# A spectral transform feeding two expert layers: where VectorE folds the next batch, and where TensorE's counts stand

## The chip, the cores and the metric

The program runs on one core of a Trainium2 chip. A core has TensorE (PE in the profile, with its weight load PEld), VectorE (DVE), ScalarE (ACT), GpSimd (POOL) and SyncE (SP); all of them work on their own instruction streams and meet at semaphores. The metric is device time of one execution in microseconds (us), the median of three runs. Beside those runs stands one profiled execution, from which all rows below are taken; they count from the start of its span.

## The reference

Eight batches of 3072 x 256 numbers go through a Fourier transform over both axes, of which the real part is kept. The 24576 rows that come out go through two layers of eight experts, each row to the one expert with the largest logit.

```python
X = np.fft.fft(x, axis=1)
X = np.fft.fft(X, axis=2)
x = X.real.astype(np.float32).reshape(B * S, D)
...
logits = x @ w_gate
expert_idx = np.argmax(logits, axis=1)
...
for e in range(E):
    mask = expert_idx == e
    h = np.maximum(x[mask] @ w1[e], 0.0)
    out[mask] = gate_w[mask, None] * (h @ w2[e])
```

The second layer does the same, with normalised rows, expert embeddings and a temperature in the place of `w_gate`.

## The kernel before

`fft_phase` comes first and `moe_phase` follows twice. The Fourier phase takes one batch after the other, and each engine has a program of its own for a batch; the order of the calls in `batch(...)` is the order on that engine. Nothing reorders them. What one batch goes through:

- SyncE loads `x` of the next batches in two halves (`next_x`, 1.5 MB each), half h as soon as folds 2h and 2h+1 of the batch ahead have read the buffer.
- **Folds** (`fold(b, i)`, i = 0 to 7, VectorE, L741, L746 and L751): each adds or subtracts two tiles of 128 x 1536 float32, all in SBUF. Folds 0 to 3 read `x`, 4 to 6 go on to the even half of the folded input, 7 to the odd half. In `batch(b)` they are called through `ahead(i)` and work for batch b+1.
- **Units** 0 to 7 (TensorE, L1028): two for each of four spectra, even and odd part. `even_n` (ScalarE) copies the even part out of PSUM, and `spectrum(b, 0..3)` (VectorE, L765 to L771) joins both.
- **Tiles** (TensorE, L1041 and L1042): the transform over the second axis, with the gate's logits as 8 more columns, 12 tiles a batch in pairs: 0, 2 and 4 in the batch itself (`now`), 6, 8 and 10 in the next one (`before`). `both_signs` (ScalarE, L551) copies each out to `ab`; two PSUM buffers alternate, so a tile waits for the copy of the tile two back.
- **Routing** (VectorE) of batch b-1 while batch b is on: `largest` (L878) and `route_first` (L886 to L830, one-hot of the best expert, counts per partition), then `counts` on TensorE (L1066, L1067: sums over partitions), then `route_b` (L842 to L873), which ends with the semaphore `dest_ok`: the destination of each row is known. `exps` (ScalarE, L584) stands between.
- **Rows**: `build_rows` (ScalarE, L527 to L532) writes the 256 columns and two extra ones of a tile pair into a ring of 8 slots (`rowbuf`), as soon as the slot's last scatters have landed (`slot_free`). Called as `rows_1` for c = 0 to 7 of batch b-1 and as `rows_2` for c = 8 to 11 of batch b-2.
- **Scatters** (GpSimd, L489): 24 indirect DMAs a batch, each writes 128 rows to the places that `dest` in SBUF names. GpSimd starts batch b after `dest_ok`, and each pair after its rows are built.
- Weights of the first layer are split into two float16 parts on the way (`prep`): expert 0 of the list in batch 1, expert 1 in batch 7, the others behind the last batch, where SyncE loads weights, TensorE extends them (L1052, L1059), ScalarE scales (`w_hi`, L579) and VectorE subtracts (`weight_low`, L795). An expert's load waits for an earlier expert's `weight_low`, and for the room that the batches leave.

Batches 2 to 5 run in a loop of two batches a turn; 0, 1, 6 and 7 are written out.

Of the kernel before, what the change touches and what calls it, by code (L numbers as in the profile page):

```python
# [263 lines left out]
def fft_phase(nc, a, rows0, rows1, w1_parts, w2_parts, k, st, sem):  # L264
# [124 lines left out]
    with block as block:  # L389
# [119 lines left out]
        def _(act):  # L509
# [37 lines left out]
            def both_signs(b, par, i):  # L547

                for t in (i, i + 1):
                    act.wait_ge(sm["d_done"], NT * b + t + 1)  # L550
                    s.activation(ab[:, par, t], d_out[:, t % 2], ACT.Identity,  # L551
                                 bias=at(g0[:, t], b)).then_inc(sm["ab_done"], 1)

            def w_squares(i, q):

                act.wait_ge(*w_in(i, q))
                if i >= 2:
                    act.wait_ge(sm["w_all"], i - 1)

                if PREP[i] == 0:  # L560
                    act.wait_ge(sm["fold"], 8 * (B - 1) + 4)
                elif PREP[i] < 3:
                    act.wait_ge(sm["fold"], 8 * B)
                elif PREP[i] < 6:
                    act.wait_ge(sm["s_done"], 8 * B)
                if i == E - 1:
                    act.wait_ge(sm["w_lo"], 2 * i)
                dst = part(i, q)[:, 0, 0:KC * F].bitcast(BF16)
                src = staged(i)[q][:, 0:w_cols[q]]
                if q:  # L570
                    dst = dst.rearrange("p (c d) -> p c d", c=FC)
                    src = src.rearrange("p (c d) -> p c d", c=FC)[:, :, 0:D]
                s.activation(dst, src, ACT.Square, accum_out=wsum[:, i % 2, q:q + 1]).then_inc(sm["w_sumsq"], 1)
# [12 lines left out]
            def batch(b, par, prev=2, prep=None):  # L586
                def rows_2(c):
                    if prev == 2:
                        build_rows(b - 2, par, c, c + 1)

                def rows_1(c0, c1):
                    if prev:
                        build_rows(b - 1, 1 - par, c0, c1)

                def before(i):
                    if prev:
                        both_signs(b - 1, 1 - par, i)

                even_n(b, 0)
                before(6)  # L600
                even_n(b, 1)
                before(8)
                rows_2(8)
                rows_2(9)
                before(10)
                rows_2(10)
                rows_2(11)
                if prep is not None:
                    w_squares(prep, 0)
                even_n(b, 2)  # L610
                if prep is not None:
                    w_squares(prep, 1)
                if prev:
                    exps(b - 1)
                else:
                    act.wait_ge(sm["init"], INIT_G0)
                both_signs(b, par, 0)
                rows_1(0, 2)
                even_n(b, 3)
                both_signs(b, par, 2)  # L620
                rows_1(2, 4)
                both_signs(b, par, 4)
                if prep is not None:
                    w_hi(prep, 0)
                rows_1(4, 6)
                if prep is not None:
                    w_hi(prep, 1)
                rows_1(6, 8)
# [41 lines left out]
        def _(dve):  # L670
# [41 lines left out]
            def feature_0(q):  # L712

                dve.wait_ge(sm["initpe"], 2 + q)
                n = KO if q else KE
                ev, od = rowbuf[0:B, 12:14, :].rearrange("p t c -> p (t c)"), d_ps[0:B, 1]
                zcol = z0[:, 2 + q:3 + q]
                i0 = n - KO
                init.step(v.tensor_copy(ev[:, 0:n], d_ps[0:B, 0, 0:n]))
                init.step(v.scalar_tensor_tensor(g0r[:, q, 0:n], ev[:, 0:n], zcol, od[:, 0:n], ALU.add, ALU.add))  # L720
                init.step(v.scalar_tensor_tensor(g0r[:, q, n:H], ev[:, i0:i0 + H - n], zcol, od[:, i0:i0 + H - n],
                                                 ALU.add, ALU.subtract))
                if q == 0:
                    init.step(v.scalar_tensor_tensor(g0mid[0:B, :], ev[:, 0:1], zcol, od[:, 0:1], ALU.add, ALU.subtract))
                assert init.n == (INIT_F0, INIT_F1)[q]
# [170 lines left out]
            def batch(b, par, first=False, last=False, prep=None):  # L896
                opp = 1 - par

                def ahead(i):
                    if not last:  # L900
                        fold(b + 1, i)

                ahead(0)
                spectrum(b, 0)
                ahead(1)
                if first:
                    feature_0(0)
                ahead(2)
                spectrum(b, 1)
                ahead(3)  # L910
                if first:
                    feature_0(1)
                else:
                    largest(b - 1, opp)
                    route_first(b - 1, opp)
                spectrum(b, 2)
                ahead(4)
                if first:
                    feature_0_turned()
                else:  # L920
                    route_b(b - 1, T1, ids[:], opp, oob[:])
                ahead(5)
                ahead(6)
                if prep is not None:
                    weight_scales(prep)
                spectrum(b, 3)
                ahead(7)
                if prep is not None:
                    weight_low(prep, 0)
                    weight_low(prep, 1)  # L930
# [49 lines left out]
        def _(pe):  # L980
# [88 lines left out]
            def batch(b, first=False, prep=None):  # L1069

                def before(i):
                    if not first:
                        tiles(b - 1, i)

                def now(i):
                    tiles(b, i)

                unit(b, 0)
                unit(b, 1)
                before(6)  # L1080
                unit(b, 2)
                before(8)
                unit(b, 3)
                before(10)
                if first:
                    feature_0(1)
                unit(b, 4)
                if prep is not None:
                    extend(prep, 0)
                unit(b, 5)  # L1090
                if first:
                    feature_0_turned()
                else:
                    counts(b - 1)
                now(0)
                unit(b, 6)
                now(2)
                if prep is not None:
                    extend(prep, 1)
                    weight_total(prep)  # L1100
                unit(b, 7)
                now(4)
# [633 lines left out]
```

## Time and profile before

| | |
|---|---|
| median of 3 runs | 2834.62 us (2832.5 to 2835.73) |
| the profiled execution | 2831.34 us, its span 2829.4 us |
| first scatter | 87.78 us |
| Fourier phase and weights end, first expert matmul group | 466.78 us |
| the two expert layers | 466.78 to 2829.4 us |

The profile names an instruction by its line, its engine and its operation, with the tile it writes and the tiles it reads. In square brackets stands how long the engine was idle before it, and what ended that. Under a count such as x24 the instructions of a group are added up.

### The profile page before, as it was taken

To read this page: it belongs to the slowest core of one execution; us is meant where nothing else is said; L and a number is where in the kernel's file an instruction comes from. 1 tells how busy PE (TensorE), PEld (TensorE's weight loads), DVE (VectorE), ACT (ScalarE), POOL (GpSimd) and SP (SyncE) were. 2 spreads that over 40 slices of the span, in tenths; PEclk is the share of its full clock that TensorE was granted. 3 is DMA by queue.
4 is the path that set the end of the run, shared out by engine and by line. 5 is a ranking of instruction groups with operands and counts; after the bars stand their busy time and mean duration, and the time that the engine had idled before them with its cause. 6 is when DMAs were issued, how large, how long until landed. Compare 5 with 4: busy or idle time off the path is not lost. (4 is left out here: it accounts for less than half of the span.)

```text
span 2829.4 us, 79248 instructions
## 1 busy us (share of the span) xinstructions
PE 2594.8 (92%) x21956; PEld 2249.1 (79%) x21957; DVE 1625.4 (57%) x5409; ACT 1154.8 (41%) x2740; POOL 756.6 (27%) x715
## 2 busy tenths in 40 slices
PE   7877635999999999999999949999999999999997
PEld 4555435888888888888888838888888888888886
DVE  6877433777878778787778733333333333333332
ACT  1544544545544445454544413333333333333332
POOL 0688740222222222222222211111111111111111
PEclk9988856999999999999999969999999999999999
DMA  6543454122222222222221171111111111111110
GB/s 261 198 165 129 155 190 144 47 75 79 86 84 87 75 77 75 74 75 73 82 75 57 57 285 46 47 48 49 46 50 45 50 46 48 45 52 45 48 45 18
DMA packets 95434, 242.86 MB, mean 86 GB/s; under 512 B 17469, under 2 KB 35401, under 8 KB 88656
## 3 DMA queue, kind: packets, MB, share of 16 engines
q1 hardware_dynamic: 63968, 161.47, 17.5%
q0 software_dynamic: 29040, 75.94, 7.5%
q10 hardware_dynamic: 2304, 4.23, 0.4%
q14 instruction: 96, 0.79, 0.1%
q8 instruction: 26, 0.43, 0.1%
HBM read 144.14 MB, written 101.24 MB: 87 GB/s over the span
## 5 line engine op out<-in xcount | busy, mean ns | idle before, releaser
L1357 PE MATMUL m_y_ps<-wall,m_h 128*128 x9888 | 1132.9, 275 | 6.9 <-ACT m_h L1423 3.3
L1333 PE MATMUL m_h_ps<-m_xT,wall 128*128 128x256 f16 x9888 | 1117.5, 273 | 6.7 <-issue 3.4
L1357 PEld LDWEIGHTS m_y_ps<-wall,m_h 128*128 128x128 f16 x9888 | 962.0, 98 | 142.3 <-issue 13.1
L1333 PEld LDWEIGHTS m_h_ps<-m_xT,wall 128*128 x9888 | 969.2, 98 | 122.7 <-issue 7.9
L1423 ACT ACTIVATE m_h<-m_h_ps 128x512 f16<-128x512 f32 x824 | 483.7, 598 | 866.9 <-PE m_h_ps L1333 864.1
L1530 DVE SCALAR_TENSOR_TENSOR m_h<-m_h_ps,m_h 128x512 f16<-128x512 f32 x824 | 550.7, 689 | 373.9 <-ACT m_h L1423 362.0
L1706 POOL DMA_INDIRECT rows<-m_xout,m_dest x206 | 233.8, 1135 | 850.8 <-DVE m_xout L1614 817.4
L1706 POOL DMA_INDIRECT out<-m_xout,m_dest x206 | 200.3, 972 | 961.4 <-ACT m_xout L1431 928.1
L489 POOL DMA_INDIRECT rows<-rowbuf,dest x192 | 242.6, 1263 | 167.0 <-ACT rowbuf L532 115.2
L1442 ACT ACTIVATE m_sq<-m_y_ps 128x256 f32<-128x256 f32 x206 | 77.0, 379 | 355.7 <-PE m_y_ps L1357 355.7
L1431 ACT ACTIVATE m_xout<-m_y_ps,m_sc 128x256 f32<-128x256 f32 x412 | 172.3, 471 | 120.5 <-DVE m_sc L1566 109.2
L1543 DVE TENSOR_SCALAR m_sc<-m_tailB,winv 128x2 f32<-128x2 f32 x103 | 23.5, 228 | 257.0 <-PE m_y_ps L1357 257.0
L1316 PE MATMUL m_t_ps<-ident,m_xin 128*128 128x128 f32 x824 | 128.2, 279 | 36.9 <-DMA m_xin<-rows 36.9
L1513 DVE TENSOR_TENSOR m_xT<-m_t_ps,m_xT 128x512 f16<-128x512 f32 x206 | 140.3, 681 | 31.6 <-ACT m_xT L1416 31.6
L1416 ACT ACTIVATE m_xT<-m_t_ps 128x512 f16<-128x512 f32 x206 | 122.7, 595 | 39.1 <-PE m_t_ps L1316 39.1
L1028 PE MATMUL s_ps<-wall 128*128 128x385 f32 (+1 forms) x384 | 134.8, 494 | 2.6 <-DVE r8m L709 2.6
L1316 PEld LDWEIGHTS m_t_ps<-ident,m_xin 128*128 128x128 f32 x824 | 92.2, 142 | 38.6 <-DMA m_xin<-rows 37.4
L1028 PEld LDWEIGHTS s_ps<-wall 128*128 128x128 f32 x384 | 74.4, 195 | 47.4 <-DVE r8m L709 3.4
L1699 POOL TENSOR_TENSOR m_sc<-m_sc,small 128x2 f32<-128x2 f32 x103 | 77.6, 754 | 72.5 <-ACT m_sq L1442 71.3
L1052 PE MATMUL x_ps<-enT,w2t 128*128 128x8 f32 x256 | 50.3, 335 | 39.4 <-DMA w2t<-in_w_turned 39.4
L1052 PEld LDWEIGHTS x_ps<-enT,w2t 128*128 128x128 f32 x256 | 49.6, 296 | 41.4 <-DMA w2t<-in_w_turned 40.3
L1041 PE MATMUL d_ps<-dc,gt 128*128 128x274 f32 x192 | 69.1, 445 | 12.6 <-ACT ab L551 12.6
(218 smaller groups left out, 1688.3 us busy)
## 6 DMA issues: line engine op xcount, KB each, us to landing
m_xin<-rows SPq DMA_DIRECT2D x206, 258.0 KB, 2.6
wall<-in_x_fold SPq DMA_DIRECT2D x16, 1536.0 KB, 7.7
m_wf<-in_moe_w SPq DMA_DIRECT2D x32, 512.0 KB, 5.7
w_parts<-m_wparts SPq DMA_DIRECT2D x16, 1024.0 KB, 8.5
wall<-w_parts SPq DMA_DIRECT2D x16, 1024.0 KB, 14.6
wall<-in_moe_w SPq DMA_DIRECT2D x20, 512.0 KB, 6.6
w2t<-in_w_turned SPq DMA_DIRECT2D x16, 512.0 KB, 3.5
rows<-zrow ACTq DMA_DIRECT2D x16, 258.0 KB, 8.0
```

The source lines that it names most:

```text
L489: nc.gpsimd.indirect_dma_start(out=rows0, out_offset=bass.IndirectOffsetOnAxis(ap=dest[:, par, t:t + 1], axis=0), in_=rowbuf[:, 2 * slot(p ...
L1028: last = t.matmul(s_ps[2 * (cl % 2) + s][:, 0:n], folds[:, cl, c, :], ctab[cl][:, c, :], start=(i == 0), stop=(i == len(chunks) - 1))
L1052: last = t.matmul(x_ps[:, r * FC // 2 + f, :], w2t[:, c, f * P:(f + 1) * P], enT[:, c, :], start=(c == 0), stop=(c == KC - 1))
L1316: last = t.transpose(t_ps[:, c, r * P:(r + 1) * P], xin[:, par, r, c * P:(c + 1) * P], ident[:])
L1333: last = t.matmul(h_ps[:, f // 2, f % 2, :], w[:, wp, c, f * P:(f + 1) * P], xT[:, par, xp, c, :], start=(n == 0), stop=(n == 3 * KC - 1))
L1357: last = t.matmul(y_ps[:, r, 0:cols], h[:, par, hp, f, r * P:(r + 1) * P], w[:, wp, f, 0:cols], start=(n == 0), stop=(n == 3 * FC - 1))
L1416: s.activation(xT[:, par, 0], t_ps[:], ACT.Identity).then_inc(sm["x_hi"], 1)
L1423: s.activation(h[:, par, 0, 2 * i:2 * i + 2, :], h_ps[:, i], ACT.Relu).then_inc(sm["h_hi"], 1)
L1431: s.activation(xout[:, par, r, 0:D], y_ps[:, r, 0:D], ACT.Identity, scale=sc[:, 3, r:r + 1]).then_inc(sm["rows_out"], 1)
L1513: v.tensor_tensor(xT[:, par, 1], t_ps[:], xT[:, par, 0], ALU.subtract).then_inc(sm["x_lo"], 1)
L1530: v.scalar_tensor_tensor(h[:, par, 1, 2 * i:2 * i + 2, :], h_ps[:, i], 0.0, h[:, par, 0, 2 * i:2 * i + 2, :], ALU.max, ALU.subtract).then_ ...
L1706: gp.indirect_dma_start(out=dst, out_offset=bass.IndirectOffsetOnAxis(ap=dest[:, par, r:r + 1], axis=0), in_=xout[:, par, r, 0:width], in_ ...
```

## The change

On VectorE, in each batch but the first, folds 0 to 3 of the next batch stand together in front of the first spectrum, where they stood one or two at a time between the spectra; folds 4 and 5 and `largest` stand between the first and the second spectrum, fold 6 between the second spectrum and `route_first`, and no fold stands between `route_first` and the end of `route_b` any more. Fold 7 stays behind the fourth spectrum. In batch 0 the folds stand behind the first two spectra. On TensorE `counts` moves behind unit 6, so that tiles 0 and 1 and unit 6 stand ahead of it. On ScalarE the copies of tiles 0 and 1 stand ahead of `exps`, the second odd `even_n` and the copies of tiles 2 and 3 come ahead of the first two row builds, and the copies of tiles 4 and 5 ahead of the next two. No instruction is added or removed.

```diff
@@ ScalarE, batch @@
                 if prep is not None:
                     w_squares(prep, 1)
+                if not prev:
+                    act.wait_ge(sm["init"], INIT_G0)
+                both_signs(b, par, 0)
                 if prev:
                     exps(b - 1)
-                else:
-                    act.wait_ge(sm["init"], INIT_G0)
-                both_signs(b, par, 0)
-                rows_1(0, 2)
                 even_n(b, 3)
                 both_signs(b, par, 2)
+                rows_1(0, 2)
+                both_signs(b, par, 4)
                 rows_1(2, 4)
-                both_signs(b, par, 4)
@@ VectorE, batch @@
-                ahead(0)
-                spectrum(b, 0)
-                ahead(1)
                 if first:
+                    spectrum(b, 0)
                     feature_0(0)
-                ahead(2)
-                spectrum(b, 1)
-                ahead(3)
-                if first:
+                    spectrum(b, 1)
                     feature_0(1)
+                    ahead(0)
+                    ahead(1)
+                    spectrum(b, 2)
+                    feature_0_turned()
+                    for i in range(2, 7):
+                        ahead(i)
                 else:
+                    for i in range(4):
+                        ahead(i)
+                    spectrum(b, 0)
+                    ahead(4)
+                    ahead(5)
                     largest(b - 1, opp)
+                    spectrum(b, 1)
+                    ahead(6)
                     route_first(b - 1, opp)
-                spectrum(b, 2)
-                ahead(4)
-                if first:
-                    feature_0_turned()
-                else:
+                    spectrum(b, 2)
                     route_b(b - 1, T1, ids[:], opp, oob[:])
-                ahead(5)
-                ahead(6)
@@ TensorE, batch @@
                 if first:
                     feature_0_turned()
-                else:
-                    counts(b - 1)
                 now(0)
                 unit(b, 6)
+                if not first:
+                    counts(b - 1)
                 now(2)
```

How the instructions then stand is shown at three places. The first is VectorE in batch 1, from the fourth fold ahead of the first spectrum to the first operation of `route_first`; L741, L746 and L751 are folds, L765 to L771 a spectrum, L878 is `largest`. Before:

```order
L741 TENSOR_TENSOR wall<-wall 128x1536
L765 TENSOR_TENSOR gt<-evs,s_ps 128x385
L767 TENSOR_TENSOR g<-evs,s_ps 128x1
L769 TENSOR_TENSOR gt<-evs,s_ps 128x383
L741 TENSOR_TENSOR wall<-wall 128x1536 x2
L765 TENSOR_TENSOR gt<-evs,s_ps 128x385
L771 TENSOR_TENSOR gt<-s_ps,evs 128x383
L741 TENSOR_TENSOR wall<-wall 128x1536
L878 TENSOR_REDUCE r<-ab 128x6
L886 TENSOR_TENSOR rt_pos<-g,r8m 128x96
```

And in the changed kernel:

```order
L741 TENSOR_TENSOR wall<-wall 128x1536 x4
L765 TENSOR_TENSOR gt<-evs,s_ps 128x385
L767 TENSOR_TENSOR g<-evs,s_ps 128x1
L769 TENSOR_TENSOR gt<-evs,s_ps 128x383
L746 TENSOR_TENSOR wall<-wall 128x2x768 x2
L878 TENSOR_REDUCE r<-ab 128x6
L765 TENSOR_TENSOR gt<-evs,s_ps 128x385
L771 TENSOR_TENSOR gt<-s_ps,evs 128x383
L751 TENSOR_TENSOR wall<-wall 128x1536
L886 TENSOR_TENSOR rt_pos<-g,r8m 128x96
```

Four folds stood ahead of the routing, in three places; seven stand there now, in three places.

The second is TensorE in batch 1, from unit 5 on; L1028 is a unit, L1066 and L1067 are `counts`, L1041 and L1042 the tiles. Before:

```order
L1028 MATMUL s_ps<-wall 128x384 x3
L1066 MATMUL r_ps<-rt_cnt,tri 128x8
L1067 MATMUL r_ps<-rt_cnt,ones 128x8
L1041 MATMUL d_ps<-dc,gt 128x274
L1042 MATMUL d_ps<-ds,gt 128x274
L1041 MATMUL d_ps<-dc,gt 128x274
L1042 MATMUL d_ps<-ds,gt 128x274
L1028 MATMUL s_ps<-wall 128x384 x3
```

In the changed kernel, where TensorE's lines count two more:

```order
L1030 MATMUL s_ps<-wall 128x384 x3
L1043 MATMUL d_ps<-dc,gt 128x274
L1044 MATMUL d_ps<-ds,gt 128x274
L1043 MATMUL d_ps<-dc,gt 128x274
L1044 MATMUL d_ps<-ds,gt 128x274
L1030 MATMUL s_ps<-wall 128x384 x3
L1068 MATMUL r_ps<-rt_cnt,tri 128x8
L1069 MATMUL r_ps<-rt_cnt,ones 128x8
```

Two tiles and a unit have passed the two small matmuls.

The third is ScalarE in batch 1 of the changed kernel, from `exps` (L584) to the first `w_hi` (L579); L551 copies tiles, L545 is an `even_n`, L530 and L532 build rows:

```order
L584 ACTIVATE rt_df<-rt_df 128x192
L545 ACTIVATE evs<-s_ps 128x384
L551 ACTIVATE ab<-d_ps,g 128x274 x2
L527 ACTIVATE rowbuf<-tail 128x8x2
...
L551 ACTIVATE ab<-d_ps,g 128x274 x2
L530 ACTIVATE rowbuf<-ab,sAB 128x2x128
L532 ACTIVATE rowbuf<-ab,sAB 128x2x128
L530 ACTIVATE rowbuf<-ab,sAB 128x2x128
L532 ACTIVATE rowbuf<-ab,sAB 128x2x128
L579 ACTIVATE wall<-wall,wsc 128x2048
```

Before, the last pair of tile copies (tiles 4 and 5) stood right in front of L579; now the four row builds do.

## Rows read from the trace of the kernel before

**Rows 1.** The page: busy time, share of the span and instructions of each engine.

```profile
PE 2594.8 (92%) x21956; PEld 2249.1 (79%) x21957; DVE 1625.4 (57%) x5409; ACT 1154.8 (41%) x2740; POOL 756.6 (27%) x715
```

**Rows 2.** Windows by stage: length; busy and count of each engine; clock, DMA, GB/s.

```profile
129.80:281.89 152.09, 119.92 (x401) 80.05 (x400) 117.18 (x181) 71.42 (x178) 122.82 (x97) 0.88 0.43 146
...
466.78:2829.40 2362.62, 2293.39 (x20842) 2035.34 (x20842) 1332.32 (x4899) 948.62 (x2330) 511.77 (x515) 0.99 0.20 67
```

**Rows 3.** Windows, GpSimd alone, from one batch's first scatter to the next's.

```profile
87.78:129.80 42.02, 34.70 (x25) 0.88 0.59 211
129.80:167.70 37.90, 30.59 (x24) 0.86 0.49 167
281.89:312.76 30.87, 23.55 (x24) 1.00 0.40 137
```

**Rows 4.** Timeline of GpSimd: single scatters; start, length, idle before.

```profile
157.41 1.61 POOL L489 DMA_INDIRECT rows<-rowbuf,dest  x1 [0.30 <-issue]
163.16 2.44 POOL L489 DMA_INDIRECT rows<-rowbuf,dest  x1 [0.30 <-DVE ids L873]
165.91 1.49 POOL L489 DMA_INDIRECT rows<-rowbuf,dest  x1 [0.30 <-issue]
...
174.81 1.81 POOL L489 DMA_INDIRECT rows<-rowbuf,dest  x1 [0.30 <-issue]
176.92 1.36 POOL L489 DMA_INDIRECT rows<-rowbuf,dest  x1 [0.30 <-issue]
...
284.44 0.97 POOL L489 DMA_INDIRECT rows<-rowbuf,dest  x1 [0.30 <-ACT rowbuf L532]
```

**Rows 5.** Timeline of VectorE in the same stretches: folds.

```profile
163.00 1.76 DVE L746 TENSOR_TENSOR wall<-wall 128x1536 f32<-128x1536 f32 x1
164.79 1.76 DVE L751 TENSOR_TENSOR wall<-wall 128x1536 f32<-128x1536 f32 x1
...
174.02 3.42 DVE L741 TENSOR_TENSOR wall<-wall 128x1536 f32<-128x1536 f32 x2
```

**Rows 6.** Timeline, batches 0 to 2: routing and folds on VectorE, first scatters.

```profile
85.52 0.18 DVE L873 TENSOR_SCALAR ids<-ids 128x24 f32<-128x24 f32 x1
87.78 2.41 POOL L489 DMA_INDIRECT rows<-rowbuf,dest  x1 [74.86 <-ACT rowbuf L532]
100.72 1.75 DVE L741 TENSOR_TENSOR wall<-wall 128x1536 f32<-128x1536 f32 x1
111.21 0.26 DVE L886 TENSOR_TENSOR rt_pos<-g,r8m 128x96 f32<-128x96 f32 x1
124.99 0.18 DVE L873 TENSOR_SCALAR ids<-ids 128x24 f32<-128x24 f32 x1
```

**Rows 7.** Timeline, batch 4: ScalarE's slot wait, the routing, TensorE's counts.

```profile
185.17 0.22 ACT L527 ACTIVATE rowbuf<-tail 128x16 f32<-128x16 f32 x1 [6.96 <-DMA rows<-rowbuf,dest]
187.76 0.36 DVE L891 TENSOR_TENSOR ab<-ab,rt_pos 128x192 f32<-128x192 f32 x1 [3.29 <-ACT ab L551]
193.92 0.19 PE L1066 MATMUL r_ps<-rt_cnt,tri 128*128 128x8 bf16 x1 [8.68 <-DVE rt_cnt L830]
201.11 0.18 DVE L873 TENSOR_SCALAR ids<-ids 128x24 f32<-128x24 f32 x1
```

**Rows 8.** Timeline, batch 7 and behind: counts, four row builds, weights, a load's landing.

```profile
293.39 0.22 ACT L527 ACTIVATE rowbuf<-tail 128x16 f32<-128x16 f32 x1 [3.27 <-DMA rows<-rowbuf,dest]
302.05 0.18 PE L1066 MATMUL r_ps<-rt_cnt,tri 128*128 128x8 bf16 x1 [3.01 <-DVE rt_cnt L830]
309.93 0.50 ACT L530 ACTIVATE rowbuf<-ab,sAB 128x256 f32<-128x256 f32 x1
...
311.12 0.50 ACT L532 ACTIVATE rowbuf<-ab,sAB 128x256 f32<-128x256 f32 x1
314.23 1.99 ACT L579 ACTIVATE wall<-wall,wsc 128x2048 f16<-128x2048 f32 x1
324.13 1.91 ACT L573 ACTIVATE wall<-wall 128x2048 bf16<-128x2048 f32 x1 [2.65 <-DMA wall<-in_moe_w]
```

## The prediction

> **What bounds the kernel now.** The page first: TensorE is busy for 92% of the span [rows 1]. The windows by stage then say that this holds behind 466.78 us only, where the two expert layers keep it busy for 2293 of 2363 us [rows 2]. Nothing of the change is there, so that part shifts as a whole, and the question is when the part ahead of 466.78 ends.
>
> In that part I looked for the engine that never waits. TensorE waits 8.68 us for the counts, ScalarE 6.96 us for scatters to land and VectorE 3.29 us for ScalarE, all in one batch [rows 7]: a large stall that the change aims at, but not proof of a bound. GpSimd's timeline is different. From 87.78 to past 312 us its scatters follow one another with the same 0.30 us between them; in the windows, 30.59 us of busy time for 24 scatters plus 24 such gaps (7.3) fill the 37.90 us from batch 1's first scatter to batch 2's [rows 3]. So GpSimd sets the pace of batches 1 to 4 (129.80 to 281.89), and the others wait for it in a ring: slot lands, ScalarE copies the last tiles, VectorE routes, TensorE counts. By the names in brackets on GpSimd's rows it "waits" for ScalarE or VectorE, but for 0.30 us, as it does behind "issue".
>
> **What makes a scatter long.** Without folds beside them 24 scatters take 23.55 us [rows 3], 0.97 each [rows 4]. With eight folds on VectorE they take 122.82/4 = 30.7 a batch [rows 2], 7.15 more. The two timelines side by side show how. The pair of folds at 174.02 passes from one to the next near 175.73: the scatter that began at 174.81 ends 0.89 behind that point (176.62), the next begins at 176.92, inside the second fold, and ends 0.84 behind that fold's end at 177.44 [rows 4, 5]. A scatter that begins during a fold stands until the fold is over, slips in at the boundary even where folds are back to back, and then needs its last 0.85 us. Hence two prices. The first fold of a group costs the time from the scatter's start to the fold's end less the 0.13 that it has had: 1.47 at 163.16, 0.64 at 157.41 [rows 4, 5]. Each following fold costs only its own pitch less a scatter's pitch of 1.28: 0.39 (1.36 less 0.97), or 0.52 where the pitch is 1.78 (1.49 less 0.97).
>
> The Trainium skill, "SBUF — State Buffer", section "Who interferes with whom", says that a VectorE instruction with two SBUF inputs contends with a GpSimd instruction that reads SBUF, and the scatter reads its destinations there; by that, the rows agree. The same section reports that tensor_tensor did not stall a DMA's descriptors. By that half alone the folds' place would be free for GpSimd and the sum below would lose its middle term: 2832.6. The 2.44 against 0.97 speaks against it.
>
> **The change part by part.**
>
> *Grouping of the folds (B).* Folds stand now in five groups a batch (7 with the next 0; 1 and 2; 3; 4; 5 and 6): five first and three following ones. 7.15 less three following (0.52, 0.39, 0.52) leaves 5.7 for five firsts, 1.15 each. Afterwards there are three groups (7 with 0, 1, 2, 3; 4 and 5; 6): three firsts and five following. Two firsts go (2.30), two following come (0.78): 1.5 less a batch, four batches, **-6.1**. Where a scatter stands when a group begins is luck: with the removed firsts at 0.64 the term is -2.0, at 1.47 it is -8.6.
>
> *Entry (A).* Batch 1's scatters must find their routing. In batch 2 VectorE never waits from its fold at 100.72 to L886 at 111.21 (10.49), so three more folds (4, 5, 6; 1.75 each) make this 15.7. From L886 to the end of L873 it took 13.96 and loses fold 4: 12.2 [rows 6]. The start moves up by 1.5, by the same step as C below, in batch 1. So the routing ends at 99.2 + 15.7 + 12.2 = 127.1 where it ended at 125.17; the first scatter follows 2.08 later, as in batch 0 (85.70 to 87.78): 129.2 for 129.80. GpSimd, which would be ready about 2 us earlier, starves there for once. Batch 0's own entry I hold at 87.78 within half a microsecond: there the moved folds fill waits of VectorE for TensorE's units, and fold 4 leaves the routing. **A = -0.6**, between -2.3 (GpSimd's own pace) and +1.
>
> *Steady batches, the rest.* TensorE no longer stands 8.7 us at the counts; tiles 0, 1 and unit 6 go ahead, and VectorE's route_b starts 1.7 us earlier without the fold. All this is hidden behind GpSimd: **0**. Cover check: the earliest first scatter of a batch is the slot's landing (S + 17.5; 167.70 to 185.17) + 2.6 to L891 + 11.8 (13.5 less fold 4) + 2.1 = S + 34.0 [rows 7], and GpSimd's new pace is 30.9 + 5.6 = 36.5. So 2.5 us of cover are left; VectorE's own work, 117.18/4 = 29.3 a batch [rows 2], fits too. What is queued behind ScalarE's earlier copies (rows for c = 2, 3 come 0.8 later) has two pairs of scatters as cover.
>
> *Exit (C).* In batch 7 there are no folds. The slot's landing at 293.39 comes from batch 5's scatters and moves with A and B. TensorE waits 3.01 us for the counts [rows 8]; now tiles 0, 1 and unit 6, stand ahead and fill it, so the rest of its batch comes 3.0 earlier. But ScalarE has its four row builds of c = 2, 3 (each 0.40 behind the one before, from 309.93 to 311.12; 1.6 together) ahead of w_hi at 314.23, which used to come right behind the copy of tile 5. **C = -1.5**, between -3.0 and 0. From w_hi on one chain leads out: weight_low, the next weights' load, which lands at 324.13 [rows 8], ScalarE, the last tiles, the last routing, and expert after expert to 466.78; no fold and no scatter limits it, so it only shifts.
>
> Sum: -0.6 - 6.1 - 1.5 = **-8.2**. The profiled execution took 2831.34 and becomes 2823.1; the runs' median lies 3.3 higher, so 2834.6 - 8.2 = **2826.4**.
>
> **Rivals.**
>
> 1. *The stalls are not saved* (grouped folds shut GpSimd out longer than the pair at 174.02 shows, or the luck of phase is bad). B between 0 and -2, A + C = -2.1: 2832.6 to 2830.5. For it: the trace has pairs only, no row of five folds. Against: in the pairs both boundaries let a scatter in.
> 2. *More than forecast.* Removed firsts at 1.47, batch 1 not starved, C in full: -8.6 - 2.3 - 3.0 = -13.9, 2820.7. It needs all three.
> 3. *Slower: the landing of the slots takes GpSimd's place.* Folds 0 to 3 in a row release both halves of the next x load within 3.4 us of each other, 3 MB in one go, just when ScalarE waits for scatters to land (S + 17.5). If the slot lands later, routing and the next batch's scatters follow. It decides beyond the cover of 2.5 us, and then each microsecond counts four times; slower than before by 5.7 takes (8.2 + 5.7)/4 = 3.5 beyond the cover, a landing at S + 23.5, 6 us later than now: about 2840. For it: in batch 7, without folds or loads, the slot lands only 11.5 behind batch 5's first scatter (281.89 to 293.39), so up to 6 of the 17.5 us are theirs already. Against: the folds themselves come earlier in the batch, so the loads may be over before.
> 4. *No effect at all*: TensorE's stall is off the path, and so would be the folds; 2834.6.
>
> **How the numbers follow.** The forecast, between -4 and -12, has 0.60, and 0.52 of it beyond -5.7; rival 1 has 0.22, rival 2 0.05, rival 3 0.08, rival 4 0.05. About 0.2% (5.7 us) is what a measurement of this kernel tells from no change. Faster 0.52 + 0.05 = 0.57; slower 0.08; within 0.35. The range leaves out the ends of rivals 2 and 3 and most of 4: 2820 to 2834.
>
> **What the changed profile would show.** GpSimd's 24 scatters of a steady batch take about 29 us busy instead of 30.7, in rows of 2.4 or less at a group's begin and 1.36 to 1.5 behind; an idle time of about 2 us ahead of batch 1's first scatter, at about 129, and none later up to batch 7; batch 5's first scatter near 275 instead of 281.89. TensorE's wait for the counts near 2 us in the loop and none in batch 7. ScalarE's first w_hi of batch 7 near 306, first expert matmuls near 458.6. The prediction is wrong if five folds in a row give rows far over 2.5 us, if GpSimd idles in every batch (then VectorE or the landings are the bound), or if 466.78 moves by another amount than 314.23.

## Result and profile after

The changed kernel takes 2822.14 us, the median of five runs (2818.06 to 2824.06), beside 2835.73 us for the kernel before in the same comparison: the ratio is 0.995, with an interval of 0.9938 to 0.9962. The median moved by -13.6 us; the two profiled executions moved by -9.1 (2831.34 to 2822.21), and against these the forecast sum of -8.2 stands. The predicted median was 2826.4.

The page's first part and the windows by stage, in the columns of [rows 1, 2]:

```profile
PE 2593.9 (92%) x21956; PEld 2246.7 (80%) x21957; DVE 1624.5 (58%) x5409; ACT 1154.8 (41%) x2740; POOL 743.8 (26%) x715
```

```profile
129.41:273.24 143.83, 118.77 (x403) 78.26 (x402) 115.60 (x181) 71.96 (x182) 114.27 (x96) 0.93 0.42 153
457.40:2820.00 2362.60, 2292.70 (x20842) 2034.97 (x20842) 1332.71 (x4899) 948.96 (x2330) 511.71 (x515) 0.99 0.21 67
```

Only GpSimd's busy time changes: 756.6 to 743.8 us over the whole span, and 122.82 to 114.27 in the stretch from batch 1's first scatter to batch 5's, which shrinks from 152.09 to 143.83. The instructions are the same; scatters have become shorter. TensorE's mean granted clock in the stretch rose too, from 0.88 to 0.93 of full speed. It is not the cause: VectorE's part alone, below, shrinks the stretch to 145.00 at 0.88. The windows for GpSimd alone, batches 0, 1 and 5, as in [rows 3]:

```profile
88.40:129.41 41.01, 30.80 (x24) 0.92 0.57 207
129.41:165.57 36.16, 28.85 (x24) 0.95 0.46 171
...
273.24:304.12 30.88, 23.56 (x25) 1.00 0.41 137
```

Batch 5, with hardly a fold beside it, is as it was (30.88 for 30.87). GpSimd's timeline from batch 1's first scatter on answers to [rows 4]; the columns are start, length, and in brackets the idle time before and what ended it:

```profile
129.41 1.68 POOL L489 DMA_INDIRECT rows<-rowbuf,dest  x1 [3.20 <-ACT rowbuf L532]
131.40 1.49 POOL L489 DMA_INDIRECT rows<-rowbuf,dest  x1 [0.30 <-ACT rowbuf L530]
133.19 1.36 POOL L489 DMA_INDIRECT rows<-rowbuf,dest  x1 [0.30 <-ACT rowbuf L530]
134.86 1.36 POOL L489 DMA_INDIRECT rows<-rowbuf,dest  x1 [0.30 <-ACT rowbuf L530]
136.53 1.36 POOL L489 DMA_INDIRECT rows<-rowbuf,dest  x1 [0.30 <-issue]
138.19 2.36 POOL L489 DMA_INDIRECT rows<-rowbuf,dest  x1 [0.30 <-issue]
140.86 1.36 POOL L489 DMA_INDIRECT rows<-rowbuf,dest  x1 [0.31 <-issue]
142.53 0.97 POOL L489 DMA_INDIRECT rows<-rowbuf,dest  x1 [0.30 <-issue]
...
236.75 1.57 POOL L489 DMA_INDIRECT rows<-rowbuf,dest  x1 [0.59 <-ACT rowbuf L532]
```

Beside them VectorE's folds and routing of the same stretch, as in [rows 5, 6]:

```profile
99.33 6.76 DVE L741 TENSOR_TENSOR wall<-wall 128x1536 f32<-128x1536 f32 x4
114.98 0.25 DVE L886 TENSOR_TENSOR rt_pos<-g,r8m 128x96 f32<-128x96 f32 x1
127.30 0.18 DVE L873 TENSOR_SCALAR ids<-ids 128x24 f32<-128x24 f32 x1
128.50 1.75 DVE L751 TENSOR_TENSOR wall<-wall 128x1536 f32<-128x1536 f32 x1
130.28 6.76 DVE L741 TENSOR_TENSOR wall<-wall 128x1536 f32<-128x1536 f32 x4
137.95 3.42 DVE L746 TENSOR_TENSOR wall<-wall 128x1536 f32<-128x1536 f32 x2
```

Five folds stand in a row from 128.50 to 137.04, and a scatter slips in at each boundary: 1.68, 1.49 and three times 1.36. The next group begins at 137.95; the scatter that starts 0.24 later stands for all of its first fold and costs 2.36, the one behind it 1.36, and outside the folds it is 0.97 again. Batch 1's first scatter waits 3.20 us for its rows; it is GpSimd's only wait over 0.6 us up to batch 7.

The waits of TensorE and ScalarE that answer to [rows 7, 8]: TensorE's counts in batches 2 and 7, ScalarE's slot wait beside batch 1's scatters, its weights in batch 7 and the load behind them. (For counts, spectra and w_hi a batch is the one that the engine works on; GpSimd's scatters are one or two behind.)

```profile
121.66 0.18 PE L1068 MATMUL r_ps<-rt_cnt,tri 128*128 128x8 bf16 x1 [2.40 <-DVE rt_cnt L830]
...
294.08 0.17 PE L1068 MATMUL r_ps<-rt_cnt,tri 128*128 128x8 bf16 x1
```

```profile
146.78 0.22 ACT L527 ACTIVATE rowbuf<-tail 128x16 f32<-128x16 f32 x1 [8.16 <-DMA rows<-rowbuf,dest]
...
304.04 1.99 ACT L579 ACTIVATE wall<-wall,wsc 128x2048 f16<-128x2048 f32 x1
314.08 1.91 ACT L573 ACTIVATE wall<-wall 128x2048 bf16<-128x2048 f32 x1 [2.80 <-DMA wall<-in_moe_w]
```

TensorE's wait at the counts is 2.40 us in batch 2 and 2.50 at most up to batch 6, where it was 7.19 in batch 2 and up to 9.39 in the others, and none is left in batch 7. ScalarE's waits for slots did not shrink: beside the scatters of batches 1 to 4 they are 8.16, 6.55, 9.66 and 6.55 us, where they were 6.75, 6.96, 7.48 and 2.64.

Where the 9.4 us between the two spans (2829.4 and 2820.0) come from, by the starts of the same instructions:

| | before | after | moved by | this stretch |
|---|---|---|---|---|
| batch 1's first scatter | 129.80 | 129.41 | -0.39 | -0.39 |
| batch 5's first scatter | 281.89 | 273.24 | -8.65 | -8.26 |
| batch 7's first w_hi | 314.23 | 304.04 | -10.19 | -1.54 |
| first expert matmuls | 466.78 | 458.51 | -8.27 | +1.92 |
| end of span | 2829.4 | 2820.0 | -9.4 | -1.1 |

Each column is one execution. The first experiment shows how far these steps move from one to the next.

### The profile page after: what moved, and what is told of

The parts are those of the page before. It is cut to its first block and busy times, and to the rows that moved or that the text cites. A ratio compares the mean times of both kernels' runs of the same rounds, so it can differ in the third digit from the quotient of the medians.

```text
span 2820.0 us, 79252 instructions
## 1 busy us (share of the span) xinstructions
PE 2593.9 (92%) x21956; PEld 2246.7 (80%) x21957; DVE 1624.5 (58%) x5409; ACT 1154.8 (41%) x2740; POOL 743.8 (26%) x715
## 5 line engine op out<-in xcount | busy, mean ns | idle before, releaser
L489 POOL DMA_INDIRECT rows<-rowbuf,dest x192 | 229.8, 1197 | 171.0 <-ACT rowbuf L532 119.7
L1043 PEld LDWEIGHTS d_ps<-dc,gt 128*128 128x128 f32 x192 | 37.6, 205 | 57.9 <-ACT ab L551 40.2
```

Of the source, the lines that this page charges most:

```text
L489: nc.gpsimd.indirect_dma_start(out=rows0, out_offset=bass.IndirectOffsetOnAxis(ap=dest[:, par, t:t + 1], axis=0), in_=rowbuf[:, 2 * slot(p ...
L1043: t.matmul(d_ps[:, r, 0:2 * CW], g[2 * q][:, cols], dc[:].rearrange("p s c -> p (s c)"), start=True, stop=False)
```

## Experiments

The kernel before stood beside all of them: 2833.66 to 2835.11 us in the median. Times are medians, ratios are to the kernel before. "Period" is the time from one batch's first scatter to the next one's, "landing" the time from it to ScalarE's L527 behind its long slot wait.

**The changed kernel again.**

> The changed kernel once more, beside the others of this group. The first comparison gave medians 13.6 us apart, while the two profiled executions lie 9.1 us apart (2831.34 and 2822.21), which is what the steps on the trace add up to. If the rest is scatter between executions, this one gives a median 9 to 14 below the kernel before, and a batch 5 whose first scatter starts within 1 us of 273.2. If something in the expert layers gains as well, their window gets shorter by several us.

2821.45 us, ratio 0.9951 (0.9937 to 0.9964); profiled 2823.12. The result repeats, the two medians 0.7 apart. Its split does not. In this second profile the stretches of the table above are -2.1 (batch 1's first scatter at 127.68), -6.8 (145.31 us to batch 5's), +0.1 (32.41 to w_hi), +0.2 and +0.1, together -8.5. Batch 1's first scatter waits 3.2 us again, batch 4's 1.9 instead of 0.59. So a single stretch moves by up to 1.7 us between two executions of one kernel, while GpSimd's busy time in the second stretch is 114.47 beside 114.27.

**VectorE's part alone.** ScalarE and TensorE keep their old orders.

```diff
                 if first:
                     feature_0_turned()
+                else:
+                    counts(b - 1)
                 now(0)
                 unit(b, 6)
-                if not first:
-                    counts(b - 1)
```

```diff
-                if not prev:
-                    act.wait_ge(sm["init"], INIT_G0)
-                both_signs(b, par, 0)
                 if prev:
                     exps(b - 1)
+                else:
+                    act.wait_ge(sm["init"], INIT_G0)
+                both_signs(b, par, 0)
+                rows_1(0, 2)
                 even_n(b, 3)
                 both_signs(b, par, 2)
-                rows_1(0, 2)
-                both_signs(b, par, 4)
                 rows_1(2, 4)
+                both_signs(b, par, 4)
```

> VectorE's new order with ScalarE and TensorE as before. Theory (GpSimd sets the pace, and grouped folds hold it up less): nearly all of the gain, 7 us: the four steady batches lose 8.3 as in the changed kernel, the entry gives 1 back since VectorE's second batch starts 1.5 later, and nothing is gained in batch 7. GpSimd's 24 scatters take 29 us busy a batch. Rival (the counts freed TensorE, and that is the gain): no more than 2 us.

2830.32 us, ratio 0.9986 (0.9977 to 0.9995): -3.3, where -7 was expected. By the same starts as in the table above: batch 1's first scatter 133.00, **+3.2**; from there to batch 5's 145.00 us, **-7.1**; from there to w_hi 35.20 for 32.34, **+2.9**. So the grouping pays here too, and the two ends give most of it back. TensorE's and VectorE's timelines in batch 2 of this kernel show what stands in the way (the folds go on past the routing that the counts need):

```profile
125.25 0.18 PE L1068 MATMUL r_ps<-rt_cnt,tri 128*128 128x8 bf16 x1 [10.40 <-DVE rt_cnt L830]
```

```profile
130.89 0.18 DVE L873 TENSOR_SCALAR ids<-ids 128x24 f32<-128x24 f32 x1
135.83 0.55 DVE L765 TENSOR_TENSOR gt<-evs,s_ps 128x384 f32<-128x384 f32 x1 [4.76 <-PE s_ps L1030]
```

The routing's counts come later on VectorE, TensorE stands 10.40 us at them with unit 6 queued behind, and VectorE then waits 4.76 us for those units at its fourth spectrum. It does so in each of batches 2 to 6, for 4.4 to 5.8 us; the changed kernel waits 0.85 at most there.

**TensorE's and ScalarE's parts without VectorE's.** The two hunks of the change alone.

> TensorE's and ScalarE's new orders with VectorE's as before. Theory: TensorE's 8.7 us wait at the counts goes from the tiles, but only the exit of batch 7 gains, 1.5 us; the first scatter of batch 5 stays at 281.9 within 1 us. Rival (the freed TensorE is the gain): 9 us or more.

2834.13 us, ratio 0.9998 (0.9988 to 1.0007): nothing. From batch 5's first scatter to w_hi it takes 30.82 for 32.34, the forecast -1.5, but this is lost before: batch 1's first scatter comes 1.4 later (131.17), and from it to batch 5's it takes 152.81 for 152.09. There GpSimd is busy for 3.2 us less (119.63) and waits for rows instead, 2.38 us ahead of batch 2 and 2.15 ahead of batch 3. The parts do not add up: 0 and -3.3 alone, -12 together. What is left is which of the two VectorE's order needs.

**VectorE's and TensorE's parts.** The changed kernel with the second of the two diffs above (ScalarE's old order) alone.

> The changed kernel with ScalarE's old order: VectorE's and TensorE's new orders together. VectorE's alone gave -3.3 us against the median of before, the other two alone nothing, all three -12.2. If it is TensorE's counts behind unit 6 that VectorE's new order needs (VectorE waits 4 to 6 us for unit 6 or 7 at the fourth spectrum when the counts, which come later, stand ahead of them), then this is the changed kernel but for its exit: 2821 to 2824, batch 1's first scatter near 129 rather than 133. ScalarE's old order even gives w_hi its place ahead of two row builds, up to 1.6 us earlier in batch 7. If the gain needs ScalarE's copies ahead of the row builds, then the tiles come later, and this gives 2827 to 2830.

2821.46 us, ratio 0.996 (0.9948 to 0.9972), which cannot be told from the changed kernel. Batch 1's first scatter stands at 129.81. The counts' place is the only difference to VectorE's part alone, and with it the entry comes 3.2 us earlier (133.00 to 129.81), the steady batches take 0.6 less (144.40) and the exit 4.3 less (35.20 to 30.93): it is the place of the counts.

**VectorE's and ScalarE's parts.** The changed kernel with the first of them (TensorE's old order) alone.

> The changed kernel with TensorE's old order: VectorE's and ScalarE's new orders together. By the first theory of the run before (it is the place of the counts that matters) this behaves like VectorE's order alone: 2829 to 2831, batch 1's first scatter near 133. By the second (ScalarE's order matters) it reaches 2822 to 2825.

2839.69 us, ratio 1.0024 (1.0016 to 1.0033): **slower than before**, and 9.4 above VectorE's part alone, which neither theory had. ScalarE's new order puts row builds behind copies of tiles and an `even_n` that TensorE makes behind the counts. Its timeline shows the wait for the first of those tiles, and the first row build behind the fourth:

```profile
130.92 0.49 ACT L551 ACTIVATE ab<-d_ps,g 128x274 f32<-128x274 f32 x1 [14.10 <-PE d_ps L1044]
...
136.51 0.21 ACT L527 ACTIVATE rowbuf<-tail 128x16 f32<-128x16 f32 x1
```

Batch 0's first scatter comes at 92.66 (87.78 before), batch 1's at 138.39, and GpSimd waits ahead of batches 1 to 4:

```profile
138.39 0.97 POOL L489 DMA_INDIRECT rows<-rowbuf,dest  x1 [6.76 <-ACT rowbuf L532]
175.80 0.97 POOL L489 DMA_INDIRECT rows<-rowbuf,dest  x1 [1.73 <-ACT rowbuf L532]
213.56 0.97 POOL L489 DMA_INDIRECT rows<-rowbuf,dest  x1 [1.70 <-ACT rowbuf L532]
250.93 0.97 POOL L489 DMA_INDIRECT rows<-rowbuf,dest  x1 [1.69 <-ACT rowbuf L532]
```

**Folds that read one input, old order.** Each fold's `tensor_tensor` of two SBUF tiles becomes a `tensor_reduce` over an axis of one element, of the same size; it leaves the addition out, so rows and their routing are other ones (the expert layers take 2.5 us longer than in the kernel before).

```diff
-                    v.tensor_tensor(sides[:, odd, h]..., xin[:, h, :, 1:P + 1],
-                                    xin[:, h, :, D - 1:P - 1:-1], ALU.subtract if odd else ALU.add)
+                    v.tensor_reduce(sides[:, odd, h]..., xin[:, h, :, 1:P + 1].unsqueeze(3), AX.X, ALU.max)
```

> The kernel before, with each fold a reduction over a single element in place of an addition of two tiles: the same output shape, about the same 1.75 us, but one SBUF input. It leaves the addition out, so the numbers it folds are others. Theory (a fold's second SBUF input is what holds a scatter up): GpSimd's 24 scatters take 23.6 us busy in every batch instead of 30.7, and the next bound takes over, the chain from slot to routing to first scatter, 33.7 a batch: 17 us less over four batches, 2 more at the entry, 19 in all, between 13 and 28. Rival (scatters are long for another reason, the loads' traffic for one): busy time stays near 30 a batch and the time within 3 us.

2821.05 us, ratio 0.9946 (0.9931 to 0.9962). First a fold of this kernel on VectorE's timeline, then the scatters beside it on GpSimd's:

```profile
132.63 1.75 DVE L741 TENSOR_REDUCE wall<-wall 128x1536 f32<-128x1536 f32 x1
```

```profile
132.86 0.97 POOL L489 DMA_INDIRECT rows<-rowbuf,dest  x1 [0.30 <-issue]
134.14 0.98 POOL L489 DMA_INDIRECT rows<-rowbuf,dest  x1 [0.30 <-ACT rowbuf L532]
```

The fold is as long as ever, 1.75, and a scatter that begins inside it takes 0.97. Over four batches GpSimd is busy for 94.30 us instead of 122.82, so it is not VectorE being busy that holds the scatters up. The edit changes the operation together with the number of inputs. What tells them apart is the spectrum, a `tensor_tensor` that reads one input from SBUF and one from PSUM. In the changed kernel a scatter begins inside it and takes 0.97 us, where a hold-up to 0.85 behind its end would make 1.18:

```profile
155.85 0.55 DVE L769 TENSOR_TENSOR gt<-evs,s_ps 128x384 f32<-128x384 f32 x1
```

```profile
156.07 0.97 POOL L489 DMA_INDIRECT rows<-rowbuf,dest  x1 [0.30 <-issue]
```

So it is the second input from SBUF. These rows agree with the Trainium skill, "SBUF — State Buffer", section "Who interferes with whom", which has tensor_reduce never contend on Trainium2, and tensor_tensor with both inputs in SBUF contend with GpSimd's reads. Its inference that tensor_tensor leaves descriptor generation alone doesn't carry over to these scatters, which take up to 2.44 us beside it.

The time fell by 12.6 us, just short of the 13 to 28 expected. From batch 1's first scatter to batch 5's the busy time is 28.5 us less and the stretch only 13.4 less (138.70), because GpSimd now waits 3.2 to 5.9 us ahead of each batch from 1 to 5. The second ring stands that close behind.

**Folds that read one input, new order.** The same edit in the changed kernel.

> The changed kernel with each fold a reduction over a single element, one SBUF input, as was done to the kernel before (the addition is left out). With no fold holding up a scatter, grouping can't matter; what differs from the same edit on the kernel before is the order alone. There the periods were 33.7 to 35.9, set by the chain slot-routing-scatter, and the exit from batch 5's first scatter to w_hi 35.5. Theory: the chain is 1.7 shorter (fold 4 is out of the routing), so periods of 32 to 33, busy 23.6 a batch, and the exit 3 to 4 shorter: first expert matmul 8 to 12 us ahead of that kernel's 455.8. Rival (the order only mattered through the folds' hold on GpSimd): within 2 us of 455.8.

2806.8 us, ratio 0.99 (0.9882 to 0.9918); one execution of 4634 us, at a granted clock of 0.555, stands outside the ratio, and its cause is open. The new order is worth 14 us even where there is no hold-up to save. GpSimd now waits 7.1 us ahead of batch 1 and 1.9 to 2.4 us ahead of batches 2 to 4, and the periods of batches 1 to 3 are 32.49, 32.74 and 32.97. With the landings at 16.10, 16.43 and 16.26 the difference is 16.4, 16.3 and 16.7: the chain of the prediction's cover check (2.6 + 11.8 + 2.1 = 16.5 behind the landing) is now the bound.

**Later loads of x.** In the changed kernel, SyncE's loads wait for later folds.

```diff
-                sp.wait_ge(sm["fold"], 8 * (b - 1) + 2 * h + 2)
+                sp.wait_ge(sm["fold"], 8 * (b - 1) + 6 + h)
```

> The changed kernel, but SyncE's loads of the next x wait for the sixth and the seventh fold of the batch ahead (where they waited for the second and the fourth), so that they start some 8 to 12 us later. It tests the third rival's mechanism: 3 MB of loads beside the scatters make these land late, and ScalarE's slot wait (6.5 to 9.7 us in the changed kernel) long. If the loads are what delays the landing, the slot wait of each batch changes by 2 us or more; if the cover of the prediction holds (the chain from slot to routing is hidden behind GpSimd), the time still stays within 2 us of the changed kernel, 2820 to 2824. If the chain is at the edge, the time moves with the slot wait, by up to 3 us a batch (either way), or the x data itself comes too late for the next batch's folds: slower, 2828 or more.

2831.7 us, ratio 0.9997 (0.9988 to 1.0006): the whole gain is gone. SyncE's queue shows the loads beside batch 1's scatters in the kernel before, the changed one and this one, in this order (the length runs from the first issue of the group to its last):

```profile
137.99 7.04 SPq L397 DMA_DIRECT2D wall<-in_x_fold  x2
```

```profile
133.87 37.85 SPq L397 DMA_DIRECT2D wall<-in_x_fold  x4
```

```profile
143.84 4.89 SPq L397 DMA_DIRECT2D wall<-in_x_fold  x2
```

Behind batch 1's first scatter they stand 8.2, 4.5 and 12.1 us; the last is just where ScalarE waits for slots. ScalarE's timeline beside the scatters of batches 1 and 2, then the first scatters of batches 2 and 3:

```profile
152.35 0.22 ACT L527 ACTIVATE rowbuf<-tail 128x16 f32<-128x16 f32 x1 [11.43 <-DMA rows<-rowbuf,dest]
...
189.72 0.22 ACT L527 ACTIVATE rowbuf<-tail 128x16 f32<-128x16 f32 x1 [11.52 <-DMA rows<-rowbuf,dest]
```

```profile
168.99 1.81 POOL L489 DMA_INDIRECT rows<-rowbuf,dest  x1 [1.86 <-ACT rowbuf L532]
206.20 1.68 POOL L489 DMA_INDIRECT rows<-rowbuf,dest  x1 [1.64 <-ACT rowbuf L532]
```

The slots land 20.64, 20.73 and 21.45 behind the first scatters of batches 1 to 3, and the periods are 37.28, 37.21 and 37.97: again 16.5 to 16.6 more than the landing. That is the third rival's mechanism, a late slot that carries the next batch with it, here brought about by later loads and not by loads in one go.

**More work on GpSimd.** The kernel before with four small memsets ahead of each batch's scatters.

```diff
                 wait_alone(pool, sm["pool_passed"], sm["dest_ok"], b + 1)
+                for i in range(4):
+                    nc.gpsimd.memset(idle_pool[:], 0.0).then_inc(sm["extra"], 1)
+                    wait_alone(pool, sm["pool_passed"], sm["extra"], 4 * b + i + 1)
```

> The kernel before, with four memsets of 128 x 192 float32 on GpSimd, each waited for, ahead of every batch's scatters. It tests the sentence that GpSimd sets the pace of batches 1 to 4. I take the memsets with their gaps at 1 to 2 us a batch; the profile gives the real figure, e. Theory (GpSimd has no slack in any batch): from batch 0's first scatter to batch 5's the time grows by 4 e to 5 e, so 4 to 10 us, and the whole by about as much: median 2839 to 2845. Rival (another chain, from slot to routing, sets the pace and GpSimd only follows it closely): the time grows by less than 2 e.

2845.79 us, ratio 1.0046 (1.0031 to 1.006): +12. The memsets and the wait behind them put the first scatter 2.25 us later than 0.30 behind the last (129.64 to 132.19 in batch 1), so 4 e to 5 e is 9.0 to 11.3; from batch 0's first scatter to batch 5's the time grew by 8.6, as the scatters' own hold-ups fell by 5.2 us in this phase. That lies just under the theory's range and well over its rival's (under 4.5), with one thing that the theory lacked. Ahead of batch 2 GpSimd waits for the routing, as its timeline shows, and ahead of batch 4 too:

```profile
168.59 0.26 POOL L488 MEMSET idle_pool<- 128x192 f32 x1 [1.45 <-DVE ids L877]
```

There the slot had landed 20.35 behind batch 1's first scatter. The memsets lie on both rings, GpSimd's own and the one through the slots, so this run shows that time in this place counts, and not that GpSimd alone sets the pace.

**Orders beyond the change.** In the changed kernel: w_hi's first half ahead of the row builds of c = 2, 3; folds 4, 5 and 6 in one group behind the second spectrum, so that there are two groups a batch; and both.

```diff
                 both_signs(b, par, 4)
-                rows_1(2, 4)
                 if prep is not None:
                     w_hi(prep, 0)
+                rows_1(2, 4)
```

```diff
-                    ahead(4)
-                    ahead(5)
                     largest(b - 1, opp)
                     spectrum(b, 1)
+                    ahead(4)
+                    ahead(5)
                     ahead(6)
```

> The changed kernel with w_hi(prep, 0) ahead of the row builds for c = 2 and 3, as before the change. Theory: the four row builds cost 1.6 us twice, at the exit (batch 7) and at the entry, since VectorE's second batch starts behind weight_low and GpSimd starves 3.2 us there. So 3.2 us less than the changed kernel: first scatter of batch 1 near 127.8, w_hi of batch 7 near 301. Rival (w_hi is not on the path at one of the ends): 1.6 or 0.

> The changed kernel with folds 4 and 5 moved behind the second spectrum, so that 4, 5 and 6 stand together: two groups of folds a batch (7 with 0 to 3; 4 to 6) in place of three. Theory by the price of a group (first fold 1.15, following 0.39): 0.76 a batch less busy time on GpSimd, 3 us over four batches, if GpSimd still sets the pace; it idled 0.6 ahead of batch 4 in the changed kernel, so the chain slot-routing-scatter may take it over and leave 1 to 2. Rival (grouping is worth nothing): 0 within 1.

> Both of the two edits before. They touch different places, so they add: 4 to 6 us less than the changed kernel, 16 to 19 less than the kernel before in the medians.

2821.03, 2817.6 and 2819.12 us, ratios 0.9948 (0.9935 to 0.9962), 0.9943 (0.9929 to 0.9956) and 0.9941 (0.9928 to 0.9955): none is told apart from the changed kernel's 0.9951, though some 3, 3 and 4 to 6 us less were expected. In the first, w_hi's first half does come 1.6 us earlier, 8.36 behind the counts instead of 9.96, and its second half does not: 13.56 behind them in both. In the second, GpSimd is busy for 113.32 us from batch 1's first scatter to batch 5's instead of 114.27, and that stretch takes 142.60 for 143.83, but batch 1's first scatter comes at 130.23 behind a wait of 4.5 us. The first of the three kernels, which keeps three groups, has 113.53 and 142.80, so the step from three groups to two is worth nothing that can be seen. The first fold of the group that it dissolves costs 0.56 to 0.81 us in the changed kernel, and not 1.15.

## Why the prediction held, and where not

Where the time falls, and its sign, were as forecast; the sizes and one attribution were not.

- **The bound.** GpSimd's scatters set the pace of batches 1 to 4, held up by two-input folds. The one-input folds confirm the hold-up directly (94.30 us busy for 122.82), and that this stretch lost 8.3 us as GpSimd's busy time lost 8.6 fits the pace. No run shows that GpSimd alone sets it: the second ring is close behind, with periods of 33.7 to 35.9 us under one-input folds, for 36.9 to 39.1 in the kernel before.
- **B, the grouping: -6.1 forecast, -8.26 measured (-6.8 in the second profile); in GpSimd's busy time it is -8.55 and -8.35. This term was sized too small.** The price of a first fold was right for the kernel before: its timeline has five in batch 1 at 1.12 in the mean, where I took 1.15. I took the same 1.15 for those that stay. In the changed trace there are 13 firsts in four batches at 0.90 in the mean (11.7 us, forecast 12 at 1.15 = 13.8), and 20 following ones at 0.42 (8.4, forecast 8.8). The prediction called the phase of the removed firsts luck and gave it a range down to -8.6; the remaining firsts' phase belonged into it as well.
- **A, the entry: -0.6 forecast, -0.39 measured (-2.1 in the second profile, where batch 0's first scatter comes 1.75 earlier already).** Routing's end 127.1 forecast, 127.48 measured. GpSimd starves for 3.2 us, not 2, since batch 0's scatters gained 3.9 us from the folds' new places.
- **C, the exit: -1.5 forecast, -1.54 measured, but +0.1 in the second profile, so that the agreement is in part luck.** Its working is not borne out either, as far as single profiles tell. The prediction took 3.0 for TensorE and gave 1.6 back for the four row builds ahead of w_hi; with ScalarE's old order, without those builds, the exit is 30.93 beside 30.80. With w_hi's first half ahead of the row builds the time stays, since the second half keeps its place behind as many builds. So the upper case of -3.0 was not to be had by that.
- **The step that failed is TensorE's move at the two ends.** The prediction gave it 1.5 us at the entry and, with ScalarE's part, 1.5 at the exit, and nothing in the steady batches ("the rest: 0"). The nothing holds within about a microsecond: VectorE's part alone takes 145.00 there, with the counts' new place 144.40 (each number here is from one profile). The two figures of 1.5 do not: the counts' place alone brings 3.2 us at the entry and 4.3 at the exit, about as much as B. By the prediction's own terms VectorE's part alone is worth -6.1 + 0.9 = -5.2, and by w_hi it was worth -1.0 (+3.2 - 7.1 + 2.9). The sum came out near because both were changed together. The prediction lacked that folds ahead of the routing make the counts late, and with them everything that TensorE has queued behind. ScalarE's part is worth nothing in it (2821.46 without it), though it costs 9.4 where TensorE's part is missing.
- **Rival 3, the slots' landing.** The formula held: the period is the landing + 16.5 in two other kernels with the new order, wherever GpSimd waits ahead of batches 2 to 4. Its direction did not: in the changed kernel the loads come 3.7 us earlier behind batch 1's first scatter, as "the loads may be over before" had it, and the slots land at 17.37 and 15.61 in batches 1 and 2, where they landed at 17.28 and 17.47. Only in batch 4 did it touch the path. ScalarE's and VectorE's rows:

```profile
209.43 0.22 ACT L527 ACTIVATE rowbuf<-tail 128x16 f32<-128x16 f32 x1 [9.66 <-DMA rows<-rowbuf,dest]
```

```profile
213.43 0.56 DVE L765 TENSOR_TENSOR gt<-evs,s_ps 128x385 f32<-128x385 f32 x1 [8.31 <-ACT evs L543]
```

  It ended as an idle 0.59 us ahead of batch 4's first scatter (1.9 in the second profile of the same kernel), where "none later" was forecast.
- **The tail: +1.92 between w_hi and the experts, -1.1 in the experts**, where the prediction had it all just shift. In the second profile of the changed kernel the first of these is +0.2 (305.40 to 458.17 is 152.77, for 152.55 before). It is not stable, and its cause is open.
- **From profile to median.** 3.3 us of the forecast's error is none of the terms: the profiled execution before stood 3.3 under its median, and I carried this over. The profiled execution after is 0.07 above its median. The terms' own error is 0.9 (2823.1 forecast for 2822.21).

Rival 1 (stalls not saved) falls with 114.27 us, rival 4 (no effect) with the ratio, and of rival 2 the grouping came true (-8.26 of -8.6), the entry and the exit did not. (A + C = -2.1 gives 2832.5, where the prediction has 2832.6 twice; nothing hangs on it.)

**Open.** Why the new order is worth 14 us with one-input folds: 9.6 us lie between batch 1's first scatter and batch 5's (138.70 to 129.09), where both kernels have GpSimd waiting, so I take it that the chain through routing became shorter (fold 4 and the stand at the counts leave it); that is argued, not shown, and which of the two gives how much was not run. Nor was a kernel with earlier loads.

## What to carry over

Price a busy engine's instructions by what stands beside them: here a group of two-input VectorE operations costs GpSimd once about 1 us and then 0.4 per operation. Going from five groups to three paid; from three to two it did not show. When an order changes on one engine, list what the other in-order engines have queued behind the result that now comes later; the change in their order is worth nothing alone and decides here between -3.3 and -12. Take a second profile before a stretch of a microsecond or two is called a term come true. Price the second ring too: a bound with 2 us of cover is a bound for the next edit.

## What was not expected of the hardware

- A fold with one SBUF input holds up no scatter: 0.97 us inside it, against up to 2.44 inside a fold of the same 1.75 us with two. A `tensor_tensor` with one input in SBUF and one in PSUM holds up none either.
- The time of x's loads bears on how fast scatters land beside them: with loads issued about 12 us behind a batch's first scatter the slot lands 20.6 to 21.5 behind it, where it landed at 17.4 and 15.6 with loads at 4.5 and 2.5 (batches 1 and 2), and the whole kernel loses 10 us.
